# Clustered attention with two expert layers: another order for the first heads

## The chip, the cores and the metric
The kernel runs on one core of one Trainium2 chip. The metric is the device time of a launch in microseconds, the median of several runs. One execution was taken by the hardware profiler; its timeline is quoted in microseconds from the start of its span.

## The reference, cut to what matters
Attention over 2 batches, 8 heads, 768 positions, 64 features, in which a query sees only the keys of its own cluster (the nearest of 16 normalised centroids of its head); then two layers of eight experts each.

```python
q_assign = np.argmax(np.einsum('bhsd,hcd->bhsc', q_n, c_n), axis=-1)
k_assign = np.argmax(np.einsum('bhsd,hcd->bhsc', k_n, c_n), axis=-1)
mask = q_assign[:, :, :, None] == k_assign[:, :, None, :]
scores = np.where(mask, scale * np.matmul(q, k.transpose(0, 1, 3, 2)), -1e9)
scores = scores - np.max(scores, axis=-1, keepdims=True)
attn = np.exp(scores)
attn = attn / (np.sum(attn, axis=-1, keepdims=True) + 1e-09)
return np.matmul(attn, v)
# then x = _moe_ref(x, ...), and _moe2_ref(x, ...)
```

## The kernel before
The 16 pairs of batch and head ("heads" 0 to 15) go through a pipeline that is written out by hand: for each engine `begin()` holds the order of the first heads, `step(s)` that of a steady step, `end()` that of the last ones. The engines meet only through semaphores, and each does its list strictly in order, so an instruction that waits holds all behind it. The two expert layers follow and take their weights through their own loops; no line of theirs is edited.

What happens to one head:
- SyncE's queue (SP) loads q and k of the head (`load`, L267 and L269; head 0's k is issued by ScalarE). Three `qk_raw` buffers rotate.
- TensorE transposes them in two halves (`turn_a(h, 0)`, `turn_a(h, 1)`, L780) into one of two PSUM banks `turn0` and `turn1`. These two banks are shared by all transpositions and by the maxima; who takes which, and after whom, is written out in `FIRST_TURNS`, and a use waits until the use two places ahead of it has been read.
- ScalarE rounds the half into `hiT` (`hi`, L345), VectorE subtracts it and keeps the rest in `loT` (`lo`, L597), which frees the bank. `hi(2, 0)` writes the buffer of head 0, so it waits for head 0's copies.
- SP copies the parts into the operand tiles, six copies of 192 KB per head (`place`, L278 to L283): two of them are what the maxima need, the other four what the scores need.
- TensorE multiplies with the centroids (`assign`, L794), VectorE makes the cluster masks (`masks`, L639 to L645), TensorE transposes them (`turn_b`, L805), ScalarE reads them out (`evac_b`, L358). For head 0 VectorE copies the key mask itself (`first_k_mask`, L650); for the others SP moves it (`place_mask`, L290).
- TensorE computes the masked scores once for their maxima in nine parts (`maxima`, L823 and L825), VectorE reduces each (L660 and L662) and splits the result into three bf16 parts (`chain`, L673 to L680), TensorE transposes these (`turn_m`, L835), ScalarE reads them out (`evac_m`, L366).
- TensorE computes the scores proper (`scores`, L852), six tiles; ScalarE takes two exponentials of each (`exp_full`, L389, `exp_high`, L398); GpSimd forms their difference in a ring of three tiles (`rest`, L523); TensorE weighs the values with both (`weigh_hi`, `weigh_lo`, L887); VectorE scales (`out`), GpSimd adds (`add_up`, L536).

All values are loaded in four quarters of four heads each by ScalarE's queue (`load_v`, L326). They are split in two fp16 parts after being scaled by a power of two, one for all of them. To find it ScalarE takes absolute values of a quarter in two instructions (`v_absolute`, L407), GpSimd adds them up in three folds per quarter (`v_topmost`, L511 to L513), VectorE takes the largest of all four (`v_widest`, L609 to L615), TensorE transposes it (`turn_v`, L894), and VectorE makes the power and its inverse in nine small steps (`v_power`, L621 to L630). `split_v(h)` on ScalarE (L376 and L377) and GpSimd (L530) waits for it. The absolute values lie in buffers of the exponentials and the folds end in `o_attn` and `o_mean`.

In VectorE's list `v_widest` stands ahead of `lo(2, 0)`, `masks(1)` and the first head's maxima; in TensorE's list `turn_a(2, 0)` stands between the two halves of `assign(0, ...)`. `warm(n)` issues n matmuls of 512 columns on a blank tile (L760) whose result nobody reads.

## Time and profile before
| | us |
|---|---|
| median of 3 runs | 679.12 (677.80 to 679.84) |
| the profiled execution | 678.05 |
| its span | 676.3 |
| TensorE busy | 636.6 (94%) |
| VectorE busy | 424.9 (63%) |
| ScalarE busy | 389.0 (58%) |
| GpSimd busy | 279.7 (41%) |

The mean granted clock of TensorE is 0.980 of 2.4 GHz. The attention takes the first 265 us or so of the span, the two expert layers the rest. Of the chain of work that ended last, 51% of the span are TensorE's. A busy share is a mean over stages that differ, so the rows below are from single stretches.

### The profile page before, as it was taken

What the parts mean: (1) busy time and instruction counts of PE and PEld (TensorE: products, weight loads), DVE (VectorE), ACT (ScalarE), POOL (GpSimd) and SP (SyncE); (2) the same over time, 40 slices, a digit from 0 to 9 for tenths busy, and PEclk for the clock granted to TensorE, in tenths of its full rate; (3) what the DMA queues carried; (4) which work ended last, traced back from release to release, by engine and by line L of the source; (5) the groups of instructions that cost most, each with busy time, mean ns of one, the idle gap of its engine ahead of it and who ended that gap; (6) DMA issues with size and microseconds to landing.
All of it is one profiled execution on the core that took longest, in us unless ns stands there. A gap on an engine that the chain in (4) does not pass through costs nothing.

```text
span 676.3 us, 14542 instructions
## 1 busy us (share of the span) xinstructions
PE 636.6 (94%) x5330; PEld 523.6 (77%) x5330; DVE 424.9 (63%) x823; ACT 389.0 (58%) x546; POOL 279.7 (41%) x268
## 2 busy tenths in 40 slices
PE   7279999999999999989999999988999999999995
PEld 4147888888888887659999999554888888788884
DVE  5178888888888877685266554557375365834711
ACT  3319989999899987523333413252366467754722
POOL 3606887888878884032132223101221321312212
PEclk8779999999999999999999999999999999999999
DMA  9906644565444475928669994291726735880110
GB/s 253 194 13 146 139 109 104 119 141 133 109 102 100 117 259 203 391 72 294 234 234 358 320 365 160 84 379 34 279 77 239 277 105 225 295 295 24 36 45 32
DMA packets 72397, 119.94 MB, mean 177 GB/s; under 512 B 31379, under 2 KB 33427, under 8 KB 72336
## 3 DMA queue, kind: packets, MB, share of 16 engines
q1 hardware_dynamic: 64000, 101.51, 48.3%
q0 software_dynamic: 4624, 12.70, 5.7%
q10 hardware_dynamic: 3712, 4.92, 2.2%
q8 instruction: 38, 0.62, 0.4%
q14 instruction: 23, 0.19, 0.1%
HBM read 87.64 MB, written 13.37 MB: 149 GB/s over the span
## 4 chain that ended last, share of the span: by engine, by line
PE 51%; DVE 4%; DMA 2%; issue 1%; ACT 1%; ACTq 0%; POOL 0%; SPq 0%; POOLq 0%; DVEq 0%
PE hT_ps_layer L1647 11%; PE y_ps_layer L1707 4%; PE hT_ps_layer L1683 4%; PE y_ps_layer L1699 4%; PE hT_ps_layer L1690 4%; PE hT_ps_layer L1684 4%; PE y_ps_layer L1704 4%; PE y_ps_layer L1658 3%; PE y_ps_layer L1662 3%; PE y_ps_layer L1665 2%; PE x_turn_layer L1633 2%; PE hT_ps_layer L1584 1%; DMA x<-x_mid 1%; PE rank_ps_layer L1671 1%; PE count_ps_layer L1671 1%
## 5 line engine op out<-in xcount | busy, mean ns | idle before, releaser
L523 POOL TENSOR_TENSOR probs_lo<-probs,probs_hi 128x768 f16<-128x768 f32 x89 | 145.2, 1652 | 32.1 <-PE pv L887 27.5
L398 ACT ACTIVATE probs_hi<-scores 128x768 f16<-128x768 f32 x96 | 77.7, 810 | 6.7 <-PE pv L877 6.4
L389 ACT ACTIVATE probs<-scores 128x768 f32<-128x768 f32 x96 | 77.6, 808 | 6.9 <-PE scores L852 6.3
L662 DVE TENSOR_REDUCE max_halves<-turn 128x1 f32<-128x512 f32 x96 | 64.5, 686 | 15.1 <-PE turn L825 14.6
L1647 PEld LDWEIGHTS hT_ps_layer<-xT_layer,w 128*128 128x128 f32 x640 | 72.9, 192 | 1.0 <-DVE xT_layer L1476 0.2
L1647 PE MATMUL hT_ps_layer<-xT_layer,w 128*128 128x128 f32 x640 | 73.1, 275 | 0.0
L1293 ACT ACTIVATE w_hi<-w 128x1024 fp32r<-128x1024 f32 x64 | 62.5, 1048 | 15.7 <-issue 14.0
L1776 POOL DMA_INDIRECT out_dram<-x,y_token_layer x17 | 23.0, 1353 | 99.5 <-ACT x L1321 99.5
L825 PE MATMUL turn<-kB,qB 96*128 96x512 f32 x96 | 44.9, 469 | 15.4 <-DVE qk_lo L597 15.0
L1298 ACT ACTIVATE hT_hi_layer<-hT_ps_layer 128x512 fp32r<-128x512 f32 x20 | 12.0, 598 | 82.2 <-PE hT_ps_layer L1647 82.2
L1526 DVE TENSOR_TENSOR xT_lo_layer<-rank_ps_layer,xT_hi_layer 128x512 fp32r<-128x512 f32 x16 | 11.1, 691 | 74.0 <-ACT xT_hi_layer L1314 71.3
L852 PE MATMUL scores<-qA,kA 128*128 128x384 f32 x192 | 54.8, 366 | 0.5 <-ACT probs_hi L398 0.4
L1683 PE MATMUL hT_ps_layer<-w_hi,xT_hi_layer 128*128 128x512 f32 x128 | 50.0, 390 | 0.3 <-DVE xT_lo_layer L1490 0.3
L1684 PE MATMUL hT_ps_layer<-w_hi,xT_lo_layer 128*128 128x512 f32 x128 | 49.9, 390 | 0.0
L852 PE MATMUL scores<-qB,kB 99*128 99x384 f32 x192 | 49.5, 339 | 0.0
L1757 POOL DMA_INDIRECT x_mid<-y_out_layer,y_token_layer x10 | 16.7, 1671 | 78.8 <-DVE y_out_layer L1519 78.8
L876 PE MATMUL pv<-v_hi_and_one,probs_hi 128*128 128x65 f16 x576 | 47.1, 194 | 0.0
L877 PE MATMUL pv<-v_lo,probs_hi 128*128 128x64 f16 x576 | 46.9, 194 | 0.0
L1372 DVE TENSOR_TENSOR w_lo<-w,w_hi 128x1024 fp32r<-128x1024 f32 x32 | 37.1, 1220 | 5.7 <-ACT w_hi L1310 5.7
L1325 ACT ACTIVATE x<-hT_ps_layer 128x512 f32<-128x512 f32 x16 | 9.4, 586 | 54.4 <-PE hT_ps_layer L1690 54.4
L876 PEld LDWEIGHTS pv<-v_hi_and_one,probs_hi 128*128 128x128 f16 x576 | 38.7, 98 | 2.2 <-issue 0.8
L660 DVE TENSOR_REDUCE max_halves<-turn 128x2 f32<-128x512 f32 x48 | 33.1, 690 | 9.5 <-PE turn L823 7.7
(260 smaller groups left out, 1533.1 us busy)
## 6 DMA issues: line engine op xcount, KB each, us to landing
w<-in_moe_w_dram SPq DMA_DIRECT2D x32, 2048.0 KB, 11.7
qk_raw<-in_q_dram SPq DMA_DIRECT2D x16, 192.0 KB, 3.3
w<-in_v_dram ACTq DMA_DIRECT2D x4, 768.0 KB, 6.7
qB<-qk_hi SPq DMA_DIRECT2D x16, 192.0 KB, 4.1
kB<-qk_hi SPq DMA_DIRECT2D x16, 192.0 KB, 4.5
qA<-qk_hi SPq DMA_DIRECT2D x16, 192.0 KB, 4.3
kA<-qk_hi SPq DMA_DIRECT2D x16, 192.0 KB, 4.6
qA<-qk_lo SPq DMA_DIRECT2D x16, 192.0 KB, 4.7
```

Source lines behind the costliest of these rows:

```text
L389: nc.scalar.activation(probs[slot][:].rearrange("p (n c) -> p n c", n=2), sc[kt % 2][:, :, 0:HALF], ACT.Exp, scale=SCALE).then_inc(probs_f ...
L398: nc.scalar.activation(p_hi[slot][:].rearrange("p (n c) -> p n c", n=2), sc[kt % 2][:, :, 0:HALF], ACT.Exp, scale=SCALE).then_inc(probs_hi ...
L523: nc.gpsimd.tensor_tensor(p_lo[slot][:], probs[slot][:], p_hi[slot][:], ALU.subtract).then_inc(p_lo_pool, 1)
L662: ins = nc.vector.tensor_reduce(mh[:, t + part // 2, 0:1], turn[b][:, 0:WIDE], AX.X, ALU.max)
L825: m = nc.tensor.matmul(turn[b][:, 0:WIDE], lhs(t + part // 2), KB[r][0:ROWS_MASK, 0:WIDE], start=True, stop=True)
L852: m = nc.tensor.matmul(sc[kt % 2][:, n, 0:HALF], lhs[:, kt * P:(kt + 1) * P], rhs[:, n * HALF:(n + 1) * HALF], start=(part == 0), stop=(pa ...
L876: nc.tensor.matmul(pv_o[:, t, :], p, v_hi[r][:, kt, 0:D + 1], start=False, stop=False, skip_group_check=True)
L877: m = nc.tensor.matmul(pv_o[:, t, 0:D], p, v_lo[r][:, kt, :], start=False, stop=(kt == T - 1), skip_group_check=True)
L1293: nc.scalar.activation(W2H[par][:, c, :], W2[par][:, c, :], ACT.Copy).then_inc(w2_hi, 1)
L1647: t = nc.tensor.matmul(hp[n][:, i * P:(i + 1) * P], W1[par][:, c, f * P:(f + 1) * P], xT[:, c, :], start=(c == 0), stop=(c == CD - 1))
L1683: nc.tensor.matmul(hp[n][:], xTH[:, c * P:(c + 1) * P], W1H[:, c, at], start=(c == 0), stop=False)
L1684: nc.tensor.matmul(hp[n][:], xTL[:, c * P:(c + 1) * P], W1H[:, c, at], start=False, stop=False)
```

## The change
- SP issues the centroids first, then the loads of heads 0 and 1. The load of head 2, the four small loads of gate weights, and the wait for the constants leave the front: head 2 is loaded behind head 0's copies, the small ones behind the load of head 4. `place` is cut in two, `place_hi` (two copies for the maxima) and `place_pairs` (four for the scores), and head 1's first part is issued ahead of the load of head 3, `place_mask(1)` ahead of the load of head 4.
- ScalarE issues the values' first quarter behind the square root, and the other three behind the first quarter's absolute value. An absolute value is one instruction of 1536 columns instead of two of 768. The third quarter's stands behind `hi(2, 1)`, the fourth's between `split_v(0)` and `split_v(1)`.
- The values have two scales: one for the first quarter (heads 0 to 3), one for the other three. `v_widest(g)`, `v_power(g)`, `turn_v(g)` and `values_wait(g)` exist for both groups; the second is worked out in the steady part (VectorE in step 1, TensorE in step 2), and GpSimd's folds of the fourth quarter stand behind `rest(0, 5)`.
- The absolute values and folds lie in the tiles `w2_0` and `w2_1`, which the experts' weights fill later, so the first exponential no longer waits for the folds.
- VectorE does `v_widest(0)` and `lo(2, 0)` behind `chain(0)`, and `masks(1)` directly behind the first key mask. TensorE does `turn_a(2, 0)` behind `turn_b(1)`. The numbers of warm-up matmuls are changed.

```diff
-    FIRST_TURNS = [("a", 0, 0), ("a", 0, 1), ("a", 1, 0), ("a", 1, 1), ("a", 2, 0), ("b", 0, 0), ("x", 0, 0), ...
+    FIRST_TURNS = [("a", 0, 0), ("a", 0, 1), ("a", 1, 0), ("a", 1, 1), ("b", 0, 0), ("x", 0, 0), ...
+                   ("x", 0, 8), ("b", 1, 0), ("a", 2, 0), ("a", 2, 1), ("m", 0, 0), ...
...
# SP
+            sp.dma_start(cen[:], centroids.rearrange("h c d -> (h c) d")).then_inc(cen_loaded, 16)
             load(0)
-            sp.dma_start(cen[:], centroids.rearrange("h c d -> (h c) d")).then_inc(cen_loaded, 16)
             load(1)
-            load(2)
-            ahead.small_loads(sp)
-            sp.wait_ge(made, ahead.MADE)
             def begin():
-                place(0)
+                place_hi(0)
+                place_pairs(0)
+                load(2)
+                place_hi(1)
                 load(3)
-                place(1)
+                place_pairs(1)
+                place_mask(1)
                 load(4)
-                place_mask(1)
-                place(2)
+                ahead.small_loads(sp)
+                place_hi(2)
+                place_pairs(2)
+                place_mask(2)
                 load(5)
-                place_mask(2)
                 load(6)
...
# ScalarE
             act.dma_start(raw[0][:, :, 1, :], kd[0]).then_inc(loaded[0], 16)
-            load_v(0)
             act.wait_ge(cen_done, 1)
             nc.scalar.activation(cen_s[:, 1:2], cen_s[:, 0:1], ACT.Sqrt).then_inc(cen_done, 1)
-            load_v(1)
+            load_v(0)
...
-                act.wait_ge(v_scaled, 1)
+                act.wait_ge(v_scaled, group(h) + 1)
...
-                    if h == 0 and kt == 0:
-                        act.wait_ge(v_halved, 3 * QUARTERS)
...
-                wait(act, v_halved, 3 * n - 2)
-                for i in range(2):
-                    at = n * VQ + i * VQ // 2
-                    nc.scalar.activation(v_abs[i], v_all[:, at:at + VQ // 2], ACT.Abs).then_inc(v_abs_done, 1)
+                wait(act, v_halved, 3 * n - 5)
+                nc.scalar.activation(v_abs[n % 2], v_all[:, n * VQ:(n + 1) * VQ], ACT.Abs).then_inc(v_abs_done, 1)
...
             def begin():
                 hi(0, 0)
                 hi(0, 1)
-                load_v(2)
-                load_v(3)
                 exp_table()
                 hi(1, 0)
                 hi(1, 1)
                 v_absolute(0)
+                load_v(1)
+                load_v(2)
+                load_v(3)
+                evac_b(0)
                 v_absolute(1)
+                evac_b(1)
                 hi(2, 0)
-                evac_b(0)
+                hi(2, 1)
                 v_absolute(2)
-                v_absolute(3)
-                evac_b(1)
-                hi(2, 1)
                 evac_m(0)
...
                 split_v(0)
+                v_absolute(3)
                 split_v(1)
...
# GpSimd
-                v_topmost(3)
                 split_v(0)
                 rest(0, 0, 1)
                 split_v(1)
                 rest(0, 2, 3, 4, 5)
+                v_topmost(3)
...
# VectorE
+            def v_widest(g):
+                dve.wait_ge(v_halved, (3, 3 * QUARTERS)[g])
+                link = link_from(dve, v_topped, VTOP * g)
+                link(nc.vector.tensor_reduce(v_top[:, g, 4:5], (v_eighths[:, 0:VQ // 8], v_eighths[:, VQ // 8:])[g], AX.X, ALU.max))
+                link(nc.vector.tensor_scalar(v_wide[:], ident[:], 0.0, v_top[:, g, 4:5], ALU.mult, ALU.add))
...
                 masks(0)
                 first_k_mask()
-                v_widest()
-                lo(2, 0)
                 masks(1)
                 maximum(0, 0, 1, 2, 3, 4, 5, 6, 7, 8)
                 chain(0)
+                v_widest(0)
+                lo(2, 0)
                 lo(2, 1)
-                v_power()
+                v_power(0)
                 masks(2)
... (step)
                 out(s)
+                if s == 1:
+                    v_widest(1)
                 maximum(s + 2, 5, 6, 7, 8)
+                if s == 1:
+                    v_power(1)
                 chain(s + 2)
...
# TensorE
-                warm(5)
+                warm(6)
                 turn_centroids()
-                warm(4)
+                warm(6)
                 turn_a(1, 0)
                 turn_a(1, 1)
+                warm(3)
                 assign(0, 0)
-                warm(2)
-                turn_a(2, 0)
                 assign(0, 1)
-                warm(8)
+                warm(10)
                 turn_b(0)
                 assign(1, 0)
                 assign(1, 1)
-                warm(2)
+                warm(3)
                 maxima(0, 0, 1)
                 warm(10)
                 maxima(0, 2)
-                warm(1)
+                warm(2)
...
                 turn_b(1)
-                warm(2)
-                turn_v()
+                turn_a(2, 0)
                 turn_a(2, 1)
                 turn_m(0)
-                values_wait()
+                turn_v(0)
+                warm(2)
+                scores(0, 0)
+                values_wait(0)
                 assign(2, 0)
-                scores(0, 0)
                 assign(2, 1)
... (step)
                 maxima(s + 1, 6)
+                if s == 2:
+                    turn_v(1)
                 sum_v(s)
...
+                if s == 2:
+                    values_wait(1)
                 assign(s + 3, 0)
```

## Rows read from the trace of the kernel before

**Rows 1.** Waits, 0 to 60 us; engine, line, releaser: total us, times, longest.
```profile
PE turn L825 <- DVE qk_lo L597: 15.0, 1, 15.0
DVE v_top L611 <- POOL o_mean L513: 13.4, 1, 13.4
...
ACT qk_hi L345 <- DMA kA<-qk_lo: 6.0, 1, 6.0
```

**Rows 2.** Stretch, length, busy us (count) PE, PEld, DVE, ACT, POOL; clock, DMA share, GB/s.
```profile
25.20:36.57 11.37, 0.00 (x0) 0.00 (x0) 2.12 (x6) 3.50 (x5) 6.77 (x6) 0.50 0.66 125
36.57:42.30 5.73, 5.70 (x14) 2.56 (x14) 3.42 (x9) 0.00 (x0) 0.00 (x0) 0.50 0.02 4
...
50.99:65.17 14.18, 13.46 (x145) 10.89 (x145) 11.08 (x26) 13.60 (x21) 9.70 (x7) 1.00 0.58 125
...
100.00:140.00 40.00, 39.95 (x548) 35.48 (x547) 34.18 (x84) 36.40 (x53) 32.88 (x24) 1.00 0.55 121
```

**Rows 3.** Timeline (start, us, instruction), 0 to 21 us; first row: a load to landing.
```profile
qk_raw<-in_q_dram SPq DMA_DIRECT2D x1, 192.0 KB, 3.2
...
2.32 2.31 DVE L573 MEMSET kB<- 3x768 f32 x3 [0.22 <-issue]
...
5.64 1.24 PE L760 MATMUL pv<-blank 128*128 128x512 bf16 x5
...
7.33 0.23 DVE L575 CUSTOM_DVE_ANT_0 centroids_work<-centroids_nat 128x64 f32<-128x64 f32 x1 [2.69 <-DMA centroids_nat<-in_centroids_dram]
...
10.27 0.44 PE L765 MATMUL cluster_logits_ps<-ident,centroids_hi_lo 128*128 128x128 f32 x2 [3.39 <-DVE centroids_hi_lo L590]
...
11.41 1.30 PE L780 MATMUL turn<-ident,qk_raw 128*128 128x128 f32 x6
...
16.71 0.57 DVE L639 TENSOR_REDUCE cluster_logits_ps<-cluster_logits_ps 128x192 f32<-128x384 f32 x1 [2.88 <-PE cluster_logits_ps L794]
...
19.99 0.96 DVE L650 CAST kB<-turn 32x768 fp32r<-32x768 bf16 x1 [0.67 <-PE turn L805]
```

**Rows 4.** Stretch of head 1's twelve assignment matmuls, line L794 alone (TensorE columns, clock).
```profile
19.67:21.21 1.54, 1.51 (x12) 1.42 (x12) 1.00 1.05 235
```

**Rows 5.** Timeline, first head's last maximum and first exponential.
```profile
46.37 0.69 DVE L662 TENSOR_REDUCE max_halves<-turn 128x1 f32<-128x512 f32 x1
...
50.99 0.81 ACT L389 ACTIVATE probs<-scores 128x768 f32<-128x768 f32 x1 [1.01 <-PE scores L852]
```

**Rows 6.** Timeline, the fourth quarter's absolute values and folds.
```profile
29.12 1.58 ACT L407 ACTIVATE probs<-w 128x768 f32<-128x768 f32 x2 [1.97 <-POOL probs L511]
...
30.77 1.80 POOL L511 TENSOR_TENSOR probs<-probs 128x768 f32<-128x768 f32 x1
...
33.72 0.59 POOL L513 TENSOR_TENSOR o_mean<-probs_lo 128x192 f32<-128x192 f32 x1
```

**Rows 7.** Timeline of GpSimd and TensorE, steps 1 and 2.
```profile
68.40 4.88 POOL L523 TENSOR_TENSOR probs_lo<-probs,probs_hi 128x768 f16<-128x768 f32 x3 [0.46 <-PE pv L887]
...
77.02 10.03 POOL L523 TENSOR_TENSOR probs_lo<-probs,probs_hi 128x768 f16<-128x768 f32 x6 [1.94 <-PE pv L887]
...
81.85 0.54 PE L887 MATMUL pv<-v_hi_and_one,probs_lo 128*128 128x65 f16 x12
```

**Rows 8.** Timeline: first and last step of `v_power`; end of `chain(3)` and its transposition.
```profile
48.98 0.28 DVE L621 TENSOR_REDUCE v_top<-cluster_logits_ps 128x1 f32<-128x128 f32 x1
...
50.72 0.15 DVE L630 TENSOR_SCALAR v_scale<-v_scale_bits 128x1 f32<-128x1 f32 x1
...
90.42 0.17 DVE L680 TENSOR_TENSOR max_parts<-cluster_logits_ps,max_parts 128x6 bf16<-128x6 f32 x1
...
91.10 0.50 PE L835 MATMUL turn<-ident_b,max_parts 128*3 128x128 bf16 x6
```

**Rows 9.** Transfers: GB/s in 40 slices of 1.5 us; head 0's first copy, us to landing.
```profile
GB/s 0 96 286 370 272 218 190 358 303 338 334 297 193 229 216 203 229 197 231 222 199 59 0 0 5 11 0 0 0 0 0 0 41 123 260 244 203 215 29 57
...
qB<-qk_hi SPq DMA_DIRECT2D x1, 192.0 KB, 8.4
```

More of the change, by code:

```diff
@@ L47, in link_from, with attention @@
     return link
-def attention(nc, new, X, q, k, v, centroids, ident, ident_b, blank, tie_b, made, v_all, ahead):
+def attention(nc, new, X, q, k, v, centroids, ident, ident_b, blank, tie_b, made, v_all, spare, ahead):
     sb, ps, sem = new
@@ L113, in attention, with group @@
     topt = sb("cluster_top_order", [P, 2 * T], F32)
-    v_up = v_bits[:, 1:2].bitcast(F32)
-    v_down = v_bits[:, 2:3].bitcast(F32)
+    v_up = [v_bits[:, g, 1:2].bitcast(F32) for g in range(2)]
+    v_down = [v_bits[:, g, 2:3].bitcast(F32) for g in range(2)]
+    EARLY = HEADS // QUARTERS
+    def group(h):
+        return int(h >= EARLY)
     mh = sb("max_halves", [P, T, 2], F32)
@@ L120, in attention @@
     o_mean = sb("o_mean", [P, T, D], F32)
-    v_abs = [probs[i][:, 0:VQ // 2] for i in range(2)]
-    v_half = probs[RING_P - 1][:, 0:VQ // 2]
-    v_quarter = p_lo[RING_P - 1][:].bitcast(F32)[:, 0:VQ // 4]
-    v_eighths = [a[:].rearrange("p t d -> p (t d)")[:, n * VQ // 8:(n + 1) * VQ // 8] for a in (o_attn, o_mean) for n in range(2)]
+    v_abs = [spare[0][:, i * VQ:(i + 1) * VQ] for i in range(2)]
+    v_half, v_quarter = spare[1][:, 0:VQ // 2], spare[1][:, VQ // 2:3 * VQ // 4]
+    v_eighths = spare[1][:, VQ:VQ + QUARTERS * VQ // 8]
     turn = [ps(f"turn{i}", [P, 512]) for i in range(2)]
@@ L313, in step @@
                 load(s + 6)
[L314 removed]
+                place_hi(s + 3)
+                place_pairs(s + 3)
             def end():
@@ L947, in begin @@
                 scores(0, 2)
-                warm(1)
                 maxima(1, 1)
                 scores(0, 3)
-                warm(1)
                 maxima(1, 2, 3)
@@ L1914, in clustered_attention_and_experts @@
         with ExitStack() as ctx:
-            attention(nc, allocators(ctx), head, q, k, v, centroids, ident, ident_b, blank, tie_b, made, v_all, ahead)
+            attention(nc, allocators(ctx), head, q, k, v, centroids, ident, ident_b, blank, tie_b, made, v_all, [w[:].rearrange("p c n -> p (c n)") for w in W2], ahead)
         consts = (blank, ident, tie, thr, below, tri, ones_b, cols, tile_no, tok_no, N_TOKENS)
```

91 lines of the change are left out of this document (45 added, 46 removed), and 2 rows, old and new, of the table FIRST_TURNS.

## The prediction

> **What bounds the kernel now.** I read the waits of the first 60 us first, then the busy time by stretch, then the timeline of the stretches around the longest wait, the transfers, and last the steady part. TensorE's longest wait is 15.0 us, for the low half of the third head [rows 1]. That subtraction stands on VectorE behind `v_widest`, which itself waited 13.4 us for GpSimd's last fold of the values, and ScalarE stood 6.0 us for a landing of head 0's copies before the transpose it needed to read was read out [rows 1]. So the order is: copies land, `hi(2,0)`, two more absolute values, two more folds, `v_widest`, `lo(2,0)`, and only then the transposition bank is free that `maxima(0, 0)` needs. The stretch table shows the price twice: TensorE does nothing from 25.20 to 36.57, and it then runs at a granted 0.50 (1.2 GHz) until 42.30 [rows 2]. From 50.99 to 65.17 ScalarE is the bound (13.60 of 14.18 us), and in the steady part TensorE is (39.95 of 40.00), with 5.82 us of slack on VectorE, 3.60 on ScalarE and 7.12 on GpSimd in those 40 us [rows 2]. A head of the steady part takes about 13.95 us, and everything behind the first heads follows them. So the change is worth what it shortens up to the first exponential, less what it puts into ScalarE's queue before the steady part and into anyone's critical work within it.
>
> **Start, up to the first masks.** VectorE's memsets end at 4.63 (2.32 + 2.31), and its centroid work starts at 7.33 because the centroids land late; TensorE turns the result at 10.27, 2.94 later [rows 3]. With centroids first in SP's queue they land before 4.63 (the load now first in that queue, six times their size, landed 3.2 us after its issue at 0.8, [rows 3]), so VectorE starts at 4.65 and the turn at 7.59. The values' first load, issued behind the square root instead of at 1.5, and the third head's loads no longer share the queues with head 1's loads, so these are there in time. Six warm-up matmuls at full clock are 1.3 us (five took 1.24), hence `turn_a(1)` starts at 9.3 instead of 11.41 [rows 3]. It takes 0.85 instead of 1.30 if the clock is full, ScalarE's and VectorE's halves hide under it, three warm-ups are 0.6, and the twelve assignment matmuls take 1.5 at full clock [rows 4] where they straddled a warm-up pair and the third head's turn at half clock. Sum: 9.3 + 0.8 + 0.6 + 1.4 = 12.1 for the first step of `masks(0)`, against 16.71 [rows 3]. Bounds: 11.5, and 14 if clock or loads don't follow.
>
> **From the masks to the first maxima.** From the start of `masks(0)` to the end of `first_k_mask` is 16.71 to 20.95, 4.24 us [rows 3], so the key mask is there at 16.35. ScalarE's read of the turned masks (0.8, beside it) is free: `v_absolute(0)` runs at about 10.8 to 12.3 and the three issues of loads behind it end at 14.1. TensorE has `assign(1)` and three warm-ups, to 17.1. With the third head moved away no bank waits for it: `maxima(0, 0)` starts at 17.1 instead of 36.6, where the idle stretch ends [rows 2].
>
> **The first head's maxima.** VectorE does `masks(1)` first (2.6 us: the copy of the key mask at 19.99 stood 0.67 idle, so the first head's ended at 19.32, [rows 3]), to 19.15; the ten warm-ups, at full clock 2.2 us, let `maxima(0, 2)` go at 20.1. Seven more reductions of 0.69 follow, but two warm-ups of 0.21 and a maxima of 0.34 give TensorE a beat of 0.77, so the last reduction starts at 25.4 and ends at 26.1; before, it is 46.37 + 0.69 = 47.06 [rows 5]. Gain at this point: 21.0 us. Here I weigh the clock: rows show 0.50 after TensorE had stood still and 1.00 after it had worked through 36.57 to 42.30 [rows 2]; in the new order it stands nowhere longer than about 1 us, so I take full clock, and rival C has the price of half.
>
> **From the last maximum to the first exponential.** Before: 50.99 - 47.06 = 3.93 us [rows 5]. Now VectorE does the chain (1.44), `v_widest(0)` (a reduction of 192 columns, 0.36, and the widening, 0.29) and `lo(2, 0)` (0.56) before `turn_m(0)` has its bank; and ScalarE does, from the last maximum on, `evac_b(1)` (0.9), two halves `hi(2, *)` with their turns (1.1) and `v_absolute(2)` before `evac_m(0)`. The absolute value is 1.5 us (a pair of half the width takes 1.58, [rows 6]). 2.0 + 1.5 + 0.8 + 1.0 = 5.3, so 1.4 us are lost. Bounds: 0.7 if the order on ScalarE lets `evac_m` in early, 3 if the second value load lands late. First exponential: 31.4, a gain of 19.6.
>
> **Before the steady part.** `v_absolute(3)` stands on ScalarE between the splits of head 0 and 1, where ScalarE has no idle time in 14.18 us beyond 0.6 [rows 2]: all of its 1.5 us counts. Gain 18.1. (Bounds 0.9 and 1.5.)
>
> **In the steady part.** `v_topmost(3)`, 3.54 us from first to last fold (30.77 to 34.31, [rows 6]), stands on GpSimd between `rest(0, 5)` and `rest(1, 0)`. The idle time there is 0.46. `rest(1, 3..5)` start behind `rest(1, 0..2)`, the addition and a split: 68.40 + 3.08 + 4.88 + 0.99 + 0.88 = 78.2 in the old time, against 77.02; the third of them ends at 82.03 now, and TensorE's matmuls on them stand at 81.85 [rows 7], so they have no slack: 1.1 us lost. Bounds 0 and 2.
> The second half of the scale stands on VectorE in step 1: a reduction of 576 columns (0.75 by its two widths 384 and 192) and the widening, 1.1 with gaps, then nine small steps from 48.98 to 50.87, 1.9 us [rows 8]. All are ahead of `chain(3)`, which now ends at 90.42 + 0.17 while TensorE turns its result at 91.10 [rows 8]: 0.5 of slack, and 0.3 of idle before the last reductions. 3.0 - 0.8 = 2.2 lost. Bounds 0.5 and 3. The added transpose is 0.3 us at most, taken in the same wait.
>
> **Sum.** 21.0 - 1.4 - 1.5 - 1.1 - 2.2 = 14.8 us. The profiled execution took 678.05; 678.05 - 14.8 = 663.2. The median shown, 679.12, is 1.07 above it: 664.3 is the prediction. Nothing behind head 3 is edited, the layers follow their own chain, so this is carried to the end.
>
> **Transfers.** Moves and loads fill the queues from 4 to 33 us, at 190 to 370 GB/s and 250 on average [rows 9]: five heads' loads of 384 KB, 3 MB of values and twelve copies of 192 KB, 7.3 MB. They remain, but less is wanted early: to turn the third head at about 26 there must be landed three heads' loads, at worst all values, and head 0's six copies, 5.4 MB, which 250 GB/s from 3.5 us on bring at 25. Head 1's copies follow by 32, where `maxima(1, 0)` asks for them behind two exponentials. The cover is about 1 us, and a first copy of head 0 had 8.4 us from issue to landing while the values' loads ran on ScalarE's queue [rows 9].
> The Trainium skill ("DMA: Bandwidth & Descriptors", Queues, rings and completion order) has each DMA engine take turns between the queues that have work. By that rule head 0's copies would get half the rate beside the values and cost nothing here, as in my sum; read from the 8.4 us, the copies stand until the values are through, and the sum becomes that of rival A.
>
> **Rivals.**
> *A, transfers decide.* If head 0's copies, issued at 8.6, are caught by the values' loads issued at 12.3, or the third head's load lands at 30 instead of 25 (the stretches without value loads moved only 190 to 230 GB/s, [rows 9]), `lo(2, 0)` and with it the first scores are 4 to 6 us late. Against it: between 8.6 and 12.3 the first copies have only the first quarter of the values beside them. Loss of 5.5: a gain of 9.3, 669.8.
> *B, the insertions are hidden.* The 3.3 us in steps 1 and 2 vanish in the slack of VectorE and GpSimd [rows 2]: 678.05 - 18.1 = 660.0, or 661.0. Against: slack in the mean isn't slack before `turn_m`.
> *C, half clock.* One stretch like 36.57 to 42.30 at 0.50 falls on the new first maxima or the first scores; ten warm-ups and the beat double there: about 3.4 us, so 667.7.
> *D, slower than before.* GpSimd's debt isn't paid back. Its ring of three `probs_lo` buffers ties ScalarE, GpSimd and TensorE together, and TensorE already meets `rest(s, 5)` without slack [rows 7]. If the loop settles in a phase 2.0 us longer per head, fourteen heads cost 28: 678.05 - 18.1 + 28 = 688, or 689. It decides from 1.3 us per head on. Against: GpSimd idles about 1.9 us ahead of every such group [rows 7], so 3.5 are paid in two heads.
>
> **Chances.** The forecast 0.57, A 0.15, B 0.13, C 0.10, D 0.03, and 0.02 that two hitches meet and leave no difference. The likeliest case alone is 662 to 667.5. The range goes to B and its bounds below, 659, and past A above, 671. Under 0.3% (2 us), the measurement can't tell a change. Faster 0.95, same 0.02, slower 0.03.
>
> **What would show it.** In the new profile: centroid work at 4.65; `masks(0)` at 12; first maxima near 17 and no TensorE wait over 2 us before it reads 30; a clock of 1.00 throughout the first 40 us; the first exponential near 31.4; a wait of TensorE for `max_parts` of head 3 of about 2 us, and one for `probs_lo` of about 1. It is wrong if the first exponential is behind 36 (transfers or clock), or if the steady heads take more than 14 us each.

## The result, and the profile after

The changed kernel took 670.93 us (median of four executions, 668.93 to 674.09); the kernel before took 679.15 beside it (677.80 to 679.84). The ratio is 0.9883, with a 95% interval from 0.9851 to 0.9915: faster by 1.2%, 8.2 us. The direction was forecast and the time lies just inside the range, but the forecast time is missed: 14.8 us were expected, and little more than half of them came. One later execution (677.15 us, in the kernel with the value loads spread) lay over 1.5% above the fastest of its kernel, and it is left out of all figures below.

The profiled execution of the changed kernel took 669.61 us, so the two profiled executions differ by 8.4 us. Its page:

```profile
span 667.9 us, 14564 instructions
...
PE 638.0 (96%) x5334; PEld 526.5 (79%) x5342; DVE 427.4 (64%) x832; ACT 388.5 (58%) x542; POOL 280.3 (42%) x268
...
PEclk9979999999999999999999999998999999999999
```

The clock row has a 7 in the third slice and an 8 in the twenty-eighth: TensorE is still given less than its full clock in places, and the first of them lies among the first heads, whose order was edited. The timeline of the stretch that the change rewrites (start, length, engine, line, operation, and in brackets the idle time before it with its releaser):

```profile
4.67 0.22 DVE L587 CUSTOM_DVE_ANT_0 centroids_work<-centroids_nat 128x64 f32<-128x64 f32 x1
...
7.98 0.38 PE L780 MATMUL cluster_logits_ps<-ident,centroids_hi_lo 128*128 128x128 f32 x2
...
12.26 0.57 DVE L650 TENSOR_REDUCE cluster_logits_ps<-cluster_logits_ps 128x192 f32<-128x384 f32 x1 [0.69 <-PE cluster_logits_ps L809]
...
17.05 0.59 PE L840 MATMUL turn<-kB,qB 96*128 96x512 f32 x1
...
24.66 0.69 DVE L673 TENSOR_REDUCE max_halves<-turn 128x1 f32<-128x512 f32 x1
...
26.63 0.88 PE L795 MATMUL turn<-ident,qk_raw 128*128 128x128 f32 x6 [1.32 <-DMA qk_raw<-in_k_dram]
...
31.13 0.81 ACT L402 ACTIVATE probs<-scores 128x768 f32<-128x768 f32 x1 [0.71 <-PE scores L867]
...
35.05 0.77 PE L840 MATMUL turn<-kB,qB 96*128 96x512 f32 x1 [1.92 <-issue]
```

Read it against [rows 3] and [rows 5]. Every station up to the first exponential is within 0.8 us of its forecast: centroid work 4.67 (4.65), first masks 12.26 (12.1), first maxima 17.05 (17.1), last maximum ended 25.35 (26.1), first exponential 31.13 (31.4). The 15.0 us wait of [rows 1] is gone. What the forecast did not have are the waits of 1.32 and 1.92 us in two of the brackets. TensorE's waits in that stretch, and then in steps 1 and 2 (60 to 90 us):

```profile
PE turn L840 <- issue: 1.9, 1, 1.9
PE turn L795 <- DMA qk_raw<-in_k_dram: 1.3, 1, 1.3
PE turn L850 <- DVE qk_lo L609: 0.9, 1, 0.9
...
PE turn L850 <- DVE qk_lo L609: 1.8, 1, 1.8
PE cluster_logits_ps L909 <- DVE v_top_wide L625: 0.6, 1, 0.6
PE pv L902 <- POOL probs_lo L535: 0.5, 1, 0.5
```

The last three are the insertions into steps 1 and 2: the transposition behind `chain(3)` and the turn of the second scale wait 1.8 + 0.6 us for VectorE, the values' matmuls 0.5 for GpSimd. And the clock, by stretch (start:end, length, busy time of PE, PEld, DVE, ACT, POOL, granted clock, DMA share, GB/s):

```profile
31.13:49.30 18.17, 15.89 (x149) 13.89 (x149) 11.44 (x27) 15.17 (x23) 11.82 (x10) 0.81 0.67 135
...
34.00:41.00 7.00, 5.95 (x30) 5.27 (x31) 3.72 (x9) 5.47 (x8) 5.23 (x5) 0.51 0.68 146
...
456.00:461.00 5.00, 4.28 (x25) 2.42 (x26) 0.90 (x3) 0.56 (x1) 0.00 (x0) 0.66 0.07 27
```

TensorE stood 1.3 and 0.9 us between 25 and 29 us, and 1.9 us more up to 35.05. It had the lower level (0.51 is practically all 1.2 GHz) from 34 to 41 us, which is where the second head's maxima stand. The kernel before shows nothing of the kind behind its start; from 44 us to within a few us of its end it is at full clock:

```profile
44.00:672.00 628.00, 612.31 (x5234) 510.09 (x5233) 406.08 (x771) 376.64 (x528) 262.42 (x233) 1.00 0.56 179
```

Where the gain stands at five places of the two timelines:

| place | before | after | gain | forecast |
|---|---|---|---|---|
| first exponential | 50.99 | 31.13 | 19.9 | 19.6 |
| first scores of head 1 | 65.40 | 49.30 | 16.1 | 18.1 |
| last scores of the attention | 265.0 | 252.6 | 12.4 | 14.8 |
| last of the first expert layer's 640 matmuls on L1647 (L1664 after) | 423.8 | 411.3 | 12.5 | 14.8 |
| end | | | 8.4 | 14.8 |

So 2.3 us more than forecast went between the first exponential and head 1's first scores, 0.4 more in the rest of the attention, and 4.1 at the passage to the second expert layer and in its routing, where nothing was edited.

### The profile page after: what moved, and what is told of

Same layout as the page of the kernel before. It is cut to its first block, busy times and chain, and to the rows that moved or that the text cites. A ratio compares the mean times of both kernels' runs of the same rounds, so it can differ in the third digit from the quotient of the medians.

```text
span 667.9 us, 14564 instructions
## 1 busy us (share of the span) xinstructions
PE 638.0 (96%) x5334; PEld 526.5 (79%) x5342; DVE 427.4 (64%) x832; ACT 388.5 (58%) x542; POOL 280.3 (42%) x268
## 4 chain that ended last, share of the span: by engine, by line
PE 54%; DVE 3%; DMA 2%; issue 1%; ACT 0%; POOL 0%; SPq 0%; POOLq 0%; DVEq 0%; ACTq 0%
PE hT_ps_layer L1664 11%; PE y_ps_layer L1724 4%; PE y_ps_layer L1721 4%; PE hT_ps_layer L1700 4%; PE y_ps_layer L1716 4%; PE hT_ps_layer L1707 4%; PE hT_ps_layer L1701 4%; PE y_ps_layer L1675 3%; PE y_ps_layer L1679 3%; PE y_ps_layer L1682 2%; PE x_turn_layer L1650 2%; PE hT_ps_layer L1601 2%; DMA x<-x_mid 1%; PE rank_ps_layer L1688 1%; PE count_ps_layer L1688 1%
## 5 line engine op out<-in xcount | busy, mean ns | idle before, releaser
L535 POOL TENSOR_TENSOR probs_lo<-probs,probs_hi 128x768 f16<-128x768 f32 x89 | 145.2, 1651 | 35.6 <-PE pv L902 25.9
L1664 PEld LDWEIGHTS hT_ps_layer<-xT_layer,w 128*128 128x128 f32 x640 | 72.9, 192 | 1.0 <-DVE xT_layer L1493 0.2
L1664 PE MATMUL hT_ps_layer<-xT_layer,w 128*128 128x128 f32 x640 | 73.1, 275 | 0.0
L1310 ACT ACTIVATE w_hi<-w 128x1024 fp32r<-128x1024 f32 x64 | 62.5, 1047 | 15.7 <-issue 14.0
L671 DVE TENSOR_REDUCE max_halves<-turn 128x2 f32<-128x512 f32 x48 | 33.2, 692 | 11.3 <-PE turn L838 9.5
```

Of the source, the lines that this page charges most:

```text
L535: nc.gpsimd.tensor_tensor(p_lo[slot][:], probs[slot][:], p_hi[slot][:], ALU.subtract).then_inc(p_lo_pool, 1)
L1310: nc.scalar.activation(W2H[par][:, c, :], W2[par][:, c, :], ACT.Copy).then_inc(w2_hi, 1)
L1664: t = nc.tensor.matmul(hp[n][:, i * P:(i + 1) * P], W1[par][:, c, f * P:(f + 1) * P], xT[:, c, :], start=(c == 0), stop=(c == CD - 1))
```

## The experiments

The disputed thing turned out to be the clock, so each run is listed with the mean granted clock of its executions and, worked out from it, the time at the lower level: 2 x (1 - mean clock) x time, taking every moment to be at 0.50 or at 1.00. The last 10 us of each profile hold 2.2 to 5.2 of these us, behind TensorE's last matmuls, where they cost nothing. "First" and "last" are the starts of the first and last exponential in the profiled execution. The kernel before took 678.8 to 680.0 beside each of them, with a clock of 0.978 to 0.979, which is 29 to 30 us at the lower level.

| kernel | median us (all) | ratio, 95% | clock | us at half clock | first, last |
|---|---|---|---|---|---|
| the change, again | 669.63 (668.44 to 674.38) | 0.9879 [0.9852, 0.9905] | 0.988 | 15.7 | 34.3, 254.5 |
| copies of the mask ahead | 673.13 (672.45 to 674.87) | 0.9925 [0.9907, 0.9942] | 0.982 | 24.9 | 32.8, 257.5 |
| scale steps spread | 672.00 (667.22 to 674.89) | 0.9891 [0.9860, 0.9922] | 0.985 | 20.8 | 34.8, 256.9 |
| folds spread | 673.95 (669.21 to 674.24) | 0.9911 [0.9886, 0.9936] | 0.981 | 26.3 | 31.4, 257.1 |
| value loads spread | 670.94 (664.63 to 673.53) | 0.9870 [0.9828, 0.9912] | 0.987 | 17.5 | 33.2, 254.8 |
| value loads, steps and folds spread | 667.98 (665.38 to 672.41) | 0.9839 [0.9807, 0.9872] | 0.989 | 14.7 | 32.9, 253.7 |
| one scale, second left out | 665.95 (664.57 to 668.09) | 0.9813 [0.9790, 0.9836] | 0.985 | 19.7 | 33.8, 251.0 |
| before, third head late | 669.03 (668.67 to 670.53) | 0.9855 [0.9835, 0.9876] | 0.983 | 22.8 | 38.4, 254.8 |
| change, waits filled | 670.69 (668.75 to 672.57) | 0.9874 [0.9853, 0.9896] | 0.988 | 16.6 | 31.7, 255.9 |
| one scale early | 669.50 (667.96 to 670.82) | 0.9848 [0.9827, 0.9868] | 0.983 | 23.0 | 34.2, 256.8 |
| one scale early, filled | 665.43 (663.27 to 666.18) | 0.9790 [0.9769, 0.9810] | 0.994 | 7.5 | 33.4, 250.9 |
| filled and spread | 666.22 (664.33 to 669.48) | 0.9818 [0.9796, 0.9841] | 0.994 | 8.5 | 31.4, 250.4 |

### The change once more

The kernel is unedited.

> The changed kernel, unedited. In its profiled execution the attention ended 12.4 us earlier than before (last scores at 252.6 instead of 265.0), yet the execution was only 8.4 us shorter: 3.0 us went at the passage to the second expert layer (a stretch at 0.50 and a load of x that took 9.06 instead of 7.75 us), 1.4 in its routing (0.50 again). Theory 1: these 4 us are the clock's chance, not the change: in another execution the attention again ends about 12.4 us earlier, the time is between 667 and 674, and it follows the mean granted clock (0.991 gave 668.9, 0.978 gave 674.1). Rival: the new start shifts something in the later layers for good; then the passage costs 3 us more in this profile too, at the same place.

The time repeats (669.63). The inside does not. The waits of 24 to 36 us, and two of its stretches:

```profile
PE turn L795 <- DMA qk_raw<-in_k_dram: 3.8, 1, 3.8
PE turn L850 <- DVE qk_lo L609: 0.6, 1, 0.6
...
21.00:28.00 7.00, 4.01 (x24) 2.22 (x22) 5.79 (x15) 0.90 (x1) 1.95 (x3) 1.00 1.16 258
28.00:35.00 7.00, 5.62 (x25) 4.45 (x26) 2.64 (x11) 3.96 (x5) 2.49 (x2) 0.51 1.19 210
```

The same load, issued at the same time, came 14.8 us after its issue instead of 12.7; TensorE stood 3.8 us, and the lower level fell on the first scores instead of the second head's maxima. The first exponential was at 34.3, three us later, and head 1's first scores at 50.62 (gain 14.8). The three waits of steps 1 and 2 were the same to a tenth: 1.8, 0.6, 0.5. At the last scores the gain was 11.0, at the end 8.7: only 2.3 were lost behind the attention, against 4.0 in the first profile. So the rival, a loss of 3 us at the passage to the second layer in this profile too, is not borne out in that size; but 1.1 of them did come back there (see "So this is carried to the end"). The six executions went from 668.44 at a mean clock of 0.992 to 674.38 at 0.981; a line through them gives 0.40 us of time for each us at the lower level. That is an estimate from six executions, not a measured price. One number per kernel is therefore not enough; the clock belongs beside it.

### The wait for the second head's maxima

SP's queue: head 1's second group of copies and its mask copy ahead of head 3's load.

```
                 place_hi(1)
-                load(3)
                 place_pairs(1)
                 place_mask(1)
+                load(3)
```

> SP issues head 1's four pair copies and its key-mask copy ahead of head 3's load (which is wanted only at 45 us). Theory 1: maxima(1, 0), which started at 35.05 after 1.9 us of idle, waited for the key mask's landing behind head 3's load in the queue; now it starts at 33.1 to 33.5, the 0.50 stretch around 34 to 41 goes or shrinks, and scores(1, 0) start at 47.0 to 48.5 instead of 49.30: 1 to 2.5 us faster. Rival (ScalarE is the bound from the first exponential on, whatever TensorE waits): scores(1, 0) stay at 49.3, the time is unchanged.

The 1.9 us wait ahead of the second head's maxima is not there, but it was not there in the repeated run either, where the load wait before it was longer; so its removal isn't shown to be the edit's work. TensorE's wait for the third head's load was 2.0 us, between the 1.3 and 3.8 of the two profiles of the change:

```profile
PE turn L795 <- DMA qk_raw<-in_k_dram: 2.0, 1, 2.0
```

The time rose to 673.13 all the same, with 24.9 us at the lower level where the change had 19.1 and 15.7. A miss, for the forecast (1 to 2.5 us faster) and for the rival (unchanged): the time is 3.5 us above the change measured beside it, and the two intervals just don't touch. Its profile has 13.6 us at the lower level between 27 and 41 and 6.8 between 82 and 89; why they came is not known, and what the edit is worth by itself can't be told from this.

### The insertions in steps 1 and 2, one by one

VectorE: the turned maxima of the second scale taken earlier, eight of nine steps of the power behind `lo(5, 1)`.

```
+                if s == 1:
+                    v_widest(1)
...
-                if s == 1:
-                    v_widest(1)
-                    v_power(1)
+                    v_reduce(1)
...
+                if s == 1:
+                    v_rest(1)
```

> VectorE does v_widest(1) at the head of step 1 instead of behind out(1), and of v_power(1) only its first reduction stays ahead of chain(3), the eight small steps stand behind lo(5, 1). Theory 1: TensorE's waits for the chain's result (1.8 us at turn_m(3)) and for the widened maximum (0.6) go, 1.7 to 2.4 us faster. Rival: VectorE has no slack in this step at all; the waits only move to the next reductions and the time is unchanged (within 0.5 us).

GpSimd: the fourth quarter's first fold behind `rest(0, 2)`, the others behind `rest(0, 3)`.

```
-                rest(0, 2, 3, 4, 5)
-                v_topmost(3)
+                rest(0, 2)
+                v_topmost(3, 0, 0)
+                rest(0, 3)
+                v_topmost(3, 1, 2)
+                rest(0, 4, 5)
```

> GpSimd's three folds of the fourth quarter stand in its idle time of step 0 (1.70 us before rest(0, 3), 1.89 before rest(0, 4)), not between rest(0, 5) and rest(1, 0). Theory 1: TensorE's wait for rest(1, 5) (0.5 us at 66.9) and ScalarE's 0.70 for the ring go, 0.5 to 1.2 us faster. Rival: the insertion was already hidden by VectorE's debt in the same step; unchanged within 0.4 us.

With VectorE's steps spread, the wait behind `chain(3)` and that for the widened maximum go, but TensorE now waits for VectorE at the next maxima, as the rival said: 2.0 us for 2.4 (60 to 95 us):

```profile
PE turn L848 <- DVE max_halves L679: 1.8, 2, 1.2
PE turn L858 <- DVE qk_lo L609: 0.2, 1, 0.2
```

With the folds spread, GpSimd's wait is gone as expected and VectorE's two remain:

```profile
PE turn L856 <- DVE qk_lo L615: 1.8, 1, 1.8
PE cluster_logits_ps L915 <- DVE v_top_wide L631: 0.6, 1, 0.6
```

2.9 us of waits in steps 1 and 2 became 2.0 and 2.4. Neither time fell: 672.00 and 673.95, at 20.8 and 26.3 us of half clock against 15.7 for the change beside them. Both forecasts of a faster kernel (by 1.7 to 2.4 and by 0.5 to 1.2 us) missed. The two are inconclusive as times; they do show which insertion causes which wait.

### Whose transfers keep the second head's load

ScalarE issues the third and fourth quarter of the values later.

```
-                load_v(2)
-                load_v(3)
...
                 v_absolute(1)
+                load_v(2)
...
                 hi(2, 1)
+                load_v(3)
```

> ScalarE issues the values' second quarter as in the change, the third behind its absolute value (about 18 us) and the fourth behind hi(2, 1) (about 28 us), so that only one quarter at a time stands beside SP's queue. Theory 2 (transfers decide, rival A of the prediction): head 2's load landed at 26.5 to 28.7 because SP's queue moved little while three quarters of the values were under way, TensorE waited 1.3 to 4.2 us for it, and then for head 1's copies; now it lands by 23, that wait is gone, the first exponential starts at 30 to 31, scores(1, 0) at 46.5 to 48, the 0.50 stretch around 28 to 41 goes in most executions: median 665 to 668. Rival (the queues' total rate decides, 250 GB/s whoever is served): the load lands at 25 or later all the same, TensorE's waits stay, median 669 to 672.

Head 2's load landed 10.2 us after its issue at 13.69, so at 23.9. TensorE's wait for it is gone from its list for 24 to 45 us; ScalarE now waits for the values (14 to 45 us):

```profile
PE scores L867 <- ACT qB L382: 2.8, 1, 2.8
PE turn L850 <- DVE qk_lo L609: 1.2, 1, 1.2
...
ACT w L418 <- DMA w<-in_v_dram: 6.0, 2, 3.3
```

The quarter that was asked for later came later, `v_absolute(2)` stood for it ahead of `evac_m(0)`, and the first scores stood 2.8 us for that. The wait moved; it did not go. The first exponential is at 33.2, and the median of 670.94 is the rival's (669 to 672), not the 665 to 668 of the forecast. An order with `v_absolute(2)` behind `evac_m(0)` was not tried. Its executions have the widest spread of all, from 664.63 at a clock of 0.995 to 673.53 at 0.983.

The last three edits together (value loads, VectorE's steps, GpSimd's folds); head 1's copies and mask copy stand as in the change:

> The value loads spread, and also v_widest(1) at the head of step 1 with the eight small scale steps behind lo(5, 1), and the fourth quarter's folds in GpSimd's idle time of step 0. Theory 2 with theory 1: the waits in steps 1 and 2 (1.8 + 0.6 + 0.5 us) shrink to under 1.5 as well: 1 to 3 us below e5, median 662 to 666. Rival: such waits only move; same median as e5 within 1 us.

667.98 at 14.7 us of half clock: 3.0 below the value loads alone, but above the 662 to 666 that were forecast. Against the change's 669.63 at 15.7 the intervals overlap, and so they do against the value loads alone.

### What the second scale costs

Only the first quarter's scale is found, and all sixteen heads use it; the other absolute values, folds and the second scale are left out. So its time is the change without the work on the other three quarters; its results are not right.

```
     def group(h):
-        return int(h >= EARLY)
+        return 0
...
-                v_absolute(1)
...
-                v_topmost(1)
-                v_topmost(2)
-                v_topmost(3)
...
-                    v_widest(1)
...
-                    v_power(1)
```

> Only the first quarter's scale is worked out and used for all heads; the other quarters' absolute values, folds, v_widest(1), turn_v(1) and v_power(1) are left out (part of the computation is left out). This prices the second scale as a whole. Theory 1: 1.5 us of v_absolute(2) and 1.5 of v_absolute(3) on ScalarE, and 3 us in steps 1 and 2 go; a transfer wait stays: last scores at 247 to 249 instead of 252.6 to 254, median 662 to 667. Rival (transfers set the start whatever ScalarE does): only the 3 us of the steps go, median 666 to 668.

665.95, no wait over half a us in steps 1 and 2, although the load wait was 3.6 us. That is 3.7 below the change, where the forecast had charged 1.5 + 1.1 + 2.2 = 4.8 for these insertions behind the first exponential. The last scores start at 250.5, later than the 247 to 249 that were expected.

### One part of the change alone

The kernel before, with the third head turned behind `turn_b(1)` and its splits and `v_widest` put behind `evac_b(1)` and `chain(0)`. Loads, copies and the one scale stay.

```
-                   ("a", 1, 1), ("a", 2, 0), ("b", 0, 0), ...
+                   ("a", 1, 1), ("b", 0, 0), ... ("b", 1, 0), ("a", 2, 0), ("a", 2, 1), ...
...
                 warm(1)
                 turn_b(1)
-                warm(2)
-                turn_v()
+                turn_a(2, 0)
                 turn_a(2, 1)
                 turn_m(0)
+                turn_v()
+                warm(2)
```

> The kernel before with one part of the change alone: turn_a(2, 0), hi(2, 0), v_widest and lo(2, 0) stand behind turn_b(1), evac_b(1) and chain(0); the loads, the single scale and its folds stay. Theory 1: the 15 us wait of TensorE goes, maxima(0, 0) starts at 21 to 23; the first exponential must still wait for the last fold and for v_widest, so it starts at 34 to 40 instead of 50.99: 10 to 15 us faster up to there, median 664 to 670, most of what the whole change brings or more. Rival (the loads' order makes the gain): maxima(0, 0) may start early, but the first exponential stays behind 42 us, median over 671.

```profile
PE cluster_logits_ps L765 <- DVE centroids_hi_lo L590: 2.7, 1, 2.7
PE turn L835 <- DVE qk_lo L597: 2.0, 1, 2.0
...
PE turn L825 <- DMA kB<-qk_hi: 0.6, 1, 0.6
```

(TensorE's waits of 0 to 66 us.) The 15.0 us wait of [rows 1] is gone by this part alone, and the time is 669.03: as much as the whole change gives, and within what was forecast for this part (664 to 670). Its first exponential is at 38.4, four to seven us behind the changed kernel's; but it has no load wait, nothing inserted in steps 1 and 2, and its last exponential is at 254.8, where the repeated change has 254.5. What centroids first and two scales win at the start, they give back within the attention.

### The waits filled

Blank matmuls of the kind `warm` makes already (they compute nothing that is used) in the places where TensorE waits: six ahead of `turn_a(2, 0)`, three ahead of `turn_m(0)`, four instead of two ahead of the first scores, eight ahead of the second head's maxima.

```
+                warm(6)
                 turn_a(2, 0)
                 turn_a(2, 1)
+                warm(3)
                 turn_m(0)
...
-                warm(2)
+                warm(4)
                 scores(0, 0)
...
+                warm(8)
```

> The changed kernel with blank matmuls where TensorE waits among the first heads: six ahead of turn_a(2, 0), three ahead of turn_m(0), four instead of two ahead of scores(0, 0), eight ahead of maxima(1, 0); nothing else. Where TensorE would not have waited they cost time (all of them together 4 us at full clock, some 2 of it beside waits of others). Theory 3 (the missing gain is half clock after short waits): the stretches at 0.50 between 27 and 41 us go, the half-clock time per execution falls from a mean of 16 to under 11 us, median 666.5 to 669. Rival (the time is in the waits themselves, the clock only follows): median 670 to 673.

The first 66 us were at full clock. Then the unfilled waits of step 1 and 2 (1.8, 0.6, 0.5 as before) were followed by what they had not been followed by in the two profiles of the change:

```profile
74.00:78.00 4.00, 2.20 (x49) 1.95 (x45) 3.01 (x15) 1.95 (x4) 2.77 (x2) 1.00 0.43 98
78.00:88.00 10.00, 10.00 (x66) 9.40 (x66) 5.15 (x12) 5.94 (x9) 4.70 (x4) 0.52 0.50 121
```

TensorE, 2.20 us busy in 4, then works 10 us without a gap at 0.52: 66 matmuls in a stretch where the full clock passes far more (106 in the 7 us behind it). The loss had moved 45 us on. The forecast (666.5 to 669, under 11 us at the lower level) missed: 670.69 with 16.6 us is no gain on 669.63 with 15.7, and it lies where the rival put it (670 to 673). The blanks by themselves bought nothing in the changed kernel.

### One scale, early, with and without the blanks

The whole computation, with one scale for all heads as in the kernel before: all absolute values and folds early, the turn of the maxima ahead of `scores(0, 1)`, the rest of the change kept.

```
-                return int(h >= EARLY)
+                return 0
...
+                v_absolute(2)
+                v_absolute(3)
...
-                turn_v(0)
-                warm(2)
+                warm(3)
                 scores(0, 0)
-                values_wait(0)
+                turn_v(0)
```

> The order of the change, but one scale for all values as in the kernel before: all four absolute values on ScalarE ahead of evac_b(1), all folds on GpSimd early, v_widest and v_power behind lo(2, 1), turn_v ahead of scores(0, 1), nothing of it in steps 1 and 2. Complete computation. Theory 1: 1.5 us of v_absolute(2), 1.5 of v_absolute(3) and about 3 us of steps 1 and 2 are won, up to 1 lost where evac_b(1) waits for the last quarter; last scores at 247 to 250, median 664 to 667. Rival (the third head's load at 26 to 29 us sets the start, and the clock the rest): 667 to 670.

The same with blanks, six, three, three and six, at the places above:

> e10 with blank matmuls in TensorE's waits (six ahead of turn_a(2, 0), three ahead of turn_m(0), three ahead of scores(0, 0), six ahead of maxima(1, 0)). Theory 3: less time at half clock, 1 to 3 us below e10. Rival: within 1 us of e10 or above it.

These two ran beside each other. Without the blanks (669.50, above the forecast of 664 to 667 and within the rival's 667 to 670):

```profile
24.00:45.00 21.00, 16.42 (x76) 12.93 (x75) 11.13 (x34) 11.47 (x16) 10.83 (x10) 0.61 0.96 173
45.00:66.00 21.00, 20.73 (x227) 18.15 (x226) 15.28 (x34) 16.12 (x23) 14.21 (x11) 0.82 0.46 105
```

and with them:

```profile
24.00:45.00 21.00, 16.12 (x120) 10.86 (x118) 13.40 (x37) 13.94 (x19) 13.34 (x11) 1.00 1.00 179
45.00:66.00 21.00, 20.82 (x273) 18.48 (x271) 17.46 (x44) 18.89 (x28) 15.50 (x11) 1.00 0.59 133
66.00:95.00 29.00, 28.86 (x384) 25.61 (x383) 24.62 (x61) 26.38 (x38) 24.07 (x17) 1.00 0.55 122
```

TensorE is busy for as long in the first stretch (16.42 and 16.12 us) but passes 120 matmuls instead of 76, of which the blanks are only some; and 273 instead of 227 in the next one. The times are 669.50 and 665.43, their intervals against the kernel before don't touch, and nothing but work that computes nothing was added. So filling the waits was worth 4.1 us here, with 15.5 us less at the lower level, more than the 1 to 3 that were forecast. That is 0.26 us for each us at the lower level, less than the 0.40 above. The second one has the lowest median of this study, 2.1% below the kernel before. The load wait is still in it, 3.0 us; it is only no longer followed by a slow stretch.

### The change with filled waits and spread insertions

The filled kernel, with the edits of steps 1 and 2.

> e9 (the change with its waits among the first heads filled by blank matmuls), and also the second scale's steps spread as in e3 and the last folds as in e4, so that TensorE's waits of 1.8, 0.6 and 0.5 us in steps 1 and 2 shrink. Theory 3 (half clock after short waits): no stretch at 0.50 between 60 and 95 us in most executions, half-clock time under 11 us (16 in e9), median 666 to 668.5. Rival (the waits in the steps are worth only their own 2 us or are moved): median 669 to 671, half-clock time as in e9.

```profile
24.00:45.00 21.00, 19.79 (x173) 14.11 (x172) 15.60 (x47) 17.02 (x25) 12.28 (x10) 1.00 0.95 179
45.00:66.00 21.00, 19.70 (x250) 17.19 (x247) 17.48 (x40) 17.48 (x25) 17.68 (x14) 1.00 0.60 135
66.00:95.00 29.00, 28.14 (x381) 25.05 (x377) 25.18 (x68) 25.66 (x37) 23.19 (x17) 1.00 0.50 114
```

666.22: 4.5 below the filled kernel, with 8.5 us at the lower level against 16.6, and 3.4 below the change. Time and lower level are as forecast (666 to 668.5, under 11 us). Between 45 and 95 us TensorE waits 1.3 us for VectorE and 0.7 for GpSimd, against 2.4 and 0.5; 1.3 us or so of the 4.5 can't come from the clock by the 0.40 found above (8.1 x 0.40 = 3.2 can), though the spreads of both kernels are as wide as that difference. How it is split exactly is not settled.

## Why the prediction missed, by its own steps

**Start, masks, first maxima.** Right in their mechanism and within 0.8 us in every station, in the profiled execution of the change. The stall goes because the third head's turn no longer holds the bank, which the third head's late turn (with `v_widest` behind the chain) shows by itself.

**First exponential (31.4).** 31.13 and 34.3 in two executions of one kernel. The hit in the first is partly luck: the last maximum was 0.75 us early, and from there it took 5.8 us for the 5.3 that were forecast, with a wait of 1.3 for a load in it. What failed here is under "Transfers": three heads' loads and the copies were to be there at 25, with a cover of 1 us. Head 2's load landed at 26.5 and 28.7. The issues and landings of the profile after (SP's queue, 13.8 to 14.8 us, then head 0's copies):

```profile
qk_raw<-in_k_dram SPq DMA_DIRECT2D x1, 192.0 KB, 12.7
...
qB<-qk_hi SPq DMA_DIRECT2D x1, 192.0 KB, 2.8
...
kA<-qk_lo SPq DMA_DIRECT2D x1, 192.0 KB, 8.4
...
w<-in_v_dram ACTq DMA_DIRECT2D x1, 768.0 KB, 14.5
```

Head 0's copies took 2.8 to 8.4 us and had all landed by 20.2; the last load of the values, issued at 11.44, landed at 25.9 (the last row). So the first half of rival A (copies that stand until the values are through) did not happen. With the rule of the Trainium skill ("DMA: Bandwidth & Descriptors", Queues, rings and completion order) that each engine takes turns between the queues that have work, the trace agrees. The second half did, in part: head 2's load, which then shares with three loads of 768 KB and with head 0's copies ahead of it, took 12.7 to 14.8 us where the first load of the queue took 3.2 [rows 3]. With the value loads spread it landed at 23.9, but then the values were late and ScalarE stood for them. This suggests that total rate is missing and not only an order between the queues; it doesn't prove it. Rival A's 669.8 lies nearest to the measured time, but not for its reason: the first exponential of the profiled execution was on time. A queued load's landing can't be read off an average of 250 GB/s with 1 us to spare.

**The clock.** "It stands nowhere longer than about 1 us, so I take full clock" is the step that failed. TensorE stood 1.3 and 1.9 us in one profile and 3.8 in the other, and each has 7 us at 0.51 there. Rival C had the mechanism, but a chance of 0.10. Its price, 3.4 us for one stretch of 5.7, can't be set against the 4.1 us that the blanks won, as those were added to another kernel, whose profile has 24 us at the lower level between 28 and 53. The executions of the change spent 19 and 16 us in the mean at the lower level, of which 2 to 5 lie behind the last matmuls; the forecast had none but those. And the prediction's own sum contained part of its cause: it charged 2.2 and 1.1 us of waits to steps 1 and 2, where TensorE had been without a gap, and did not ask what the clock does behind them.

**Before the steady part (1.5).** 3.8 us were lost between the first exponential and head 1's first scores in the profile after. The 1.9 us wait and the stretch at 0.51 fall within it; how the 2.3 us above the forecast divide between them is not measured. In the repeat 1.9 were lost there, as its slow stretch had fallen before the first exponential; its gain at head 1's first scores is 14.8, against 16.1 and the forecast's 18.1.

**In the steady part (2.2 + 1.1).** VectorE's term was 1.8 + 0.6 = 2.4, right; GpSimd's was 0.5, half of the 1.1, within its bounds. Together 2.9 of waits for 3.3 forecast. Leaving the second scale's work out gave 3.7, at a slightly lower clock; the charge for the insertions was of the right size. Rival B (hidden) is refuted by the waits that are there, and rival D (a beat 2.0 us longer per head) by the pace: from head 1's first scores to the last scores it is 199.6 us before and 203.3 after, 3.7 more in all.

**"So this is carried to the end".** It was not, in this execution: 12.4 at the last scores, 8.4 at the end. The chain of waits, first of the changed kernel:

```profile
423.49 9.06 DMA x<-x_mid
```

then of the kernel before:

```profile
435.95 7.75 DMA x<-x_mid
```

The rows come back 1.3 us slower at the passage to the second layer. TensorE waits for them, first of the changed kernel, then of the kernel before:

```profile
PE x_turn_layer L1576 <- DMA x<-x_mid: 3.4, 2, 1.8
...
PE x_turn_layer L1559 <- DMA x<-x_mid: 2.1, 2, 1.5
```

The changed kernel then runs at 0.50 near 433 and again near 459 (0.66 in the window shown above). The losses behind the attention were 4.0 us here, 2.3 in the repeated run, 1.4 in the last experiment and 0.2 in the filled kernel with one scale, with two, one, one and no such stretch. The number of stretches varies between two executions of the same kernel. The slower rows do not: they took 8.80 to 9.22 us in the nine profiles of the change and its variants without blanks, and 7.74 to 7.99 in those of the kernel before, of its variant with the third head late, and of the three filled kernels. So a us or so of the loss at this place goes with the kernel and not with the execution, though no line of the layers is edited; why is open.

How much of the shortfall is the clock's? The nearest to an answer is the last experiment: full clock from 24 to 95 us, last scores at 249.9, a gain of 15.1 there where 14.8 was forecast, and 666.22 for 664.3 at the end. But its insertions are spread as well, which took 0.9 us of waits away. The blanks alone, in the changed kernel, gave nothing, and the 665.43 of the kernel with one scale can't be held against the forecast, as it lacks the 3.3 us charged to steps 1 and 2. So the sum of the waits was of the right size, and the term it lacked is the half clock behind short waits, for which the 4.1 us between the two kernels with one scale are the cleanest evidence. That it accounts for the whole shortfall of the change is not shown: the passage has its share. Still open: what the spread steps, the spread folds and the mask's copies are worth each by itself, since the spread between executions of one kernel (2 to 9 us) is larger.

## To carry to other kernels

Whenever an edit leaves or adds a wait of one to four us to an engine that is otherwise always busy, add a term for the half clock behind it (here 7 us at 0.51 in each profile of the change), and try blank matmuls in all such waits before judging the edit: in the first waits alone they gave nothing, in the kernel with one scale 4.1 us. Price a part alone before stacking parts: turning the third head later gave all that the change gave, and no version of the rest was clearly faster than that until the waits it made were filled. Read a time together with its mean granted clock, and a transfer's cover from what its queue will share the engines with, not from the average rate.

## What the hardware did that was not expected

- The kernel before varied by 2.0 to 3.4 us between executions, the change and its variants by 2.4 to 8.9, the highest times mostly at the lowest mean granted clock. A shorter start alone doesn't make a kernel less steady: with the third head late alone it was 1.9.
- The same three waits (1.8, 0.6 and 0.5 us at 60 to 90 us) were followed by full clock in both profiles of the change and by 10 us at 0.52 with the first waits filled. Which wait is followed by the lower level is not decided by its length alone.
- SyncE's own issues took longer while loads and copies were under way, 3.60 us for one copy and 2.99 for one load where its neighbours took 0.6 to 0.9:

```profile
13.85 0.88 SPq L276 DMA_DIRECT2D qk_raw<-in_k_dram  x1
14.83 3.60 SPq L285 DMA_DIRECT2D qB<-qk_hi  x1
...
19.95 2.99 SPq L276 DMA_DIRECT2D qk_raw<-in_k_dram  x1
```

What held them is not shown; each delays the issue of all behind it in SyncE's list.
